# All fp32 products of a tile behind the down projection, scores one tile ahead, and the last head pair's rows in three parts

## What was changed

On TensorE, a tile was: hidden products, scores and transpose of unit i, down projection, output and increment products of unit i - 1. It becomes: hidden products, down projection, scores and transpose of unit i + 1, output and increment products of unit i. The first scores of a step are issued ahead of the last down projection of the step before. VectorE's order in a tile becomes gate, mask, state sums, low part of x, low part of the gated tile, scan, whole turns, reciprocal, in all tiles of these steps; tiles 1 and 2 had an order of their own, and the state sums of unit 0 stood ahead of the gate. The scans and reciprocals run one unit further ahead. GpSimd does its two pairs of products in two places, and ScalarE splits q in the third tile of four. The last pair's rows of x are copied out and split in three separate steps, each with its own semaphore count.

```diff
@@ -24,7 +24,7 @@
 SLOTS1, SLOTS2, OWN = 6, 4, 2
 PARTS2 = TILES2 * W2COLS // W1COLS
 QUAD = 32
-EARLY = (1, 2)
+XHI = PAIRS - 1 + KT
 SCW = 2 * CHUNK
 ATW = SCW + ROWS
 INC_AT = slice(384, 384 + PAIR_E)
@@ -307,15 +307,17 @@
             def step(c, s, attend, prepare_next):
                 for i in range(TILES1):
                     t = TILES1 * c + i
-                    g = i // 4 + 1
-                    if attend and i % 4 == 2 and g > 1 and (g < PAIRS or prepare_next):
-                        decay_qk(c + 1 + g // PAIRS, g % PAIRS)
+                    g = i // BATCH + 1
+                    group = (c + 1 + g // PAIRS, g % PAIRS)
+                    ahead = attend and (g < PAIRS or prepare_next)
+                    if ahead and i % BATCH == 1:
+                        mul_inverse(*group)
                     if i:
                         pool.wait_ge(S["whole_done"], t + 1)
                         wait(pool, "cos_done", t)
                         nc.gpsimd.tensor_tensor(frac[:], turns[:], whole[:], ALU.subtract).then_inc(S["frac_done"], 1)
-                    if attend and i == 2:
-                        decay_qk(c + 1, 1)
+                    if ahead and i % BATCH == 0:
+                        mul_decay(*group)
             over_steps(pool, step)
 
             with pool.Fori(0, STEPS - 1) as t:
@@ -338,15 +340,14 @@
 
             def x_high(a, p, s):
 
-
-                g = PAIRS * a + p
-                act.wait_ge(S["y_done"], BATCH * (g + 1))
-                if p < KT:
-                    nc.scalar.activation(x_hi[0:PAIR_E, s, p], y_ps[0:PAIR_E], ACT.Copy).then_inc(S["xhi_done"], 1)
-                else:
-                    for j in range(KT):
-                        last = nc.scalar.activation(x_hi[PAIR_E:P, s, j], y_ps[QUAD * j:QUAD * (j + 1)], ACT.Copy)
-                    last.then_inc(S["xhi_done"], 1)
+                act.wait_ge(S["y_done"], BATCH * (PAIRS * a + p + 1))
+                nc.scalar.activation(x_hi[0:PAIR_E, s, p], y_ps[0:PAIR_E], ACT.Copy).then_inc(S["xhi_done"], 1)
+
+            def x_high_quad(a, j, s):
+
+                act.wait_ge(S["y_done"], UNITS * (a + 1))
+                nc.scalar.activation(x_hi[PAIR_E:P, s, j], y_ps[QUAD * j:QUAD * (j + 1)],
+                                     ACT.Copy).then_inc(S["xhi_done"], 1)
 
             def high_weights(k):
                 at = slice(k * W1COLS, (k + 1) * W1COLS)
@@ -383,7 +384,8 @@
                 if u % BATCH == 2:
                     split_queries((u // BATCH + 1) // PAIRS, (u // BATCH + 1) % PAIRS)
                 high_weights(u)
-            x_high(0, PAIRS - 1, 0)
+            for j in range(KT):
+                x_high_quad(0, j, 0)
             first_state(UNITS - 1)
 
             def g_high(t, i):
@@ -400,21 +402,21 @@
             def step(c, s, attend, prepare_next):
                 for i in range(TILES1):
                     t = TILES1 * c + i
-                    late = not attend or i in EARLY
-                    if i and not late:
-                        g_high(t - 1, i - 1)
-                    if attend and i % 4 == 1 and i > 4:
-                        x_high(c + 1, i // 4 - 1, 1 - s)
-                    if attend and i == 0:
+                    if attend:
+                        if i and i % BATCH == 0:
+                            x_high(c + 1, i // BATCH - 1, 1 - s)
                         mid_state(c + 1, i)
+                        if i:
+                            g_high(t - 1, i - 1)
                     act.wait_ge(S["h_done"], t + 1)
                     wait(act, "cos_done", t)
 
                     nc.scalar.activation(turns[:], h_ps[i % 2][:], ACT.Copy, scale=INV_TURN,
                                          bias=0.25).then_inc(S["turns_done"], 1)
-                    if attend and i:
-                        mid_state(c + 1, i)
-                    if i and late:
+                    g = i // BATCH + 1
+                    if attend and i % BATCH == 2 and (g < PAIRS or prepare_next):
+                        split_queries(c + 1 + g // PAIRS, g % PAIRS)
+                    if i and not attend:
                         g_high(t - 1, i - 1)
                     if not attend and 0 <= i - 3 < PARTS2:
                         k = i - 3
@@ -427,12 +429,13 @@
                     nc.scalar.activation(cosine[:], frac[:], ACT.Sin, scale=TURN).then_inc(S["cos_done"], 1)
                     if not attend and i == 2:
                         split_high(0, 0)
-                    g = i // 4 + 1
-                    if attend and i % 4 == 3 and (g < PAIRS or prepare_next):
-                        split_queries(c + 1 + g // PAIRS, g % PAIRS)
-                g_high(TILES1 * c + TILES1 - 1, TILES1 - 1)
+                t = TILES1 * c + TILES1 - 1
                 if attend:
-                    x_high(c + 1, PAIRS - 1, 1 - s)
+                    x_high_quad(c + 1, 0, 1 - s)
+                g_high(t, TILES1 - 1)
+                if attend:
+                    for j in range(1, KT):
+                        x_high_quad(c + 1, j, 1 - s)
                 act.wait_ge(S["acc_done"], TILES1 * (c + 1))
                 wait(act, "spilled", 16 * c)
                 for j in range(KT):
@@ -539,16 +542,16 @@
                                             ALU.add).then_inc(S["state_done"], 1)
 
             def x_low(a, p, s):
-                g = PAIRS * a + p
-                dve.wait_ge(S["xhi_done"], g + 1)
-                if p < KT:
-                    last = nc.vector.tensor_tensor(x_lo[0:PAIR_E, s, p], y_ps[0:PAIR_E],
-                                                   x_hi[0:PAIR_E, s, p].bitcast(fp32), ALU.subtract)
-                else:
-                    for j in range(KT):
-                        last = nc.vector.tensor_tensor(x_lo[PAIR_E:P, s, j], y_ps[QUAD * j:QUAD * (j + 1)],
-                                                       x_hi[PAIR_E:P, s, j].bitcast(fp32), ALU.subtract)
-                last.then_inc(S["xlo_done"], 1)
+                dve.wait_ge(S["xhi_done"], XHI * a + p + 1)
+                nc.vector.tensor_tensor(x_lo[0:PAIR_E, s, p], y_ps[0:PAIR_E],
+                                        x_hi[0:PAIR_E, s, p].bitcast(fp32), ALU.subtract).then_inc(S["xlo_done"], 1)
+
+            def x_low_quad(a, j, s):
+                dve.wait_ge(S["xhi_done"], XHI * a + PAIRS + j)
+                last = nc.vector.tensor_tensor(x_lo[PAIR_E:P, s, j], y_ps[QUAD * j:QUAD * (j + 1)],
+                                               x_hi[PAIR_E:P, s, j].bitcast(fp32), ALU.subtract)
+                if j == KT - 1:
+                    last.then_inc(S["xlo_done"], 1)
 
             def low_weights(k):
                 at = slice(k * W1COLS, (k + 1) * W1COLS)
@@ -584,7 +587,10 @@
                     x_low(0, u // BATCH - 1, 0)
                 inverse(g // PAIRS, g % PAIRS, b, g // PAIRS)
                 low_weights(u)
-            x_low(0, PAIRS - 1, 0)
+            for j in range(KT):
+                x_low_quad(0, j, 0)
+            scan(1, 1, 2)
+            inverse(1, 1, 2, 1)
 
             def gate(t, i):
 
@@ -621,37 +627,30 @@
                             nc.vector.tensor_tensor(frac[:], turns[:], whole[:],
                                                     ALU.subtract).then_inc(S["frac_done"], 1)
 
-                    g, b = (i + 2) // BATCH + 1, (i + 2) % BATCH
+                    g, b = (i + 3) // BATCH + 1, (i + 3) % BATCH
                     nxt = (c + 1 + g // PAIRS, g % PAIRS, b)
                     ahead = attend and (g < PAIRS or prepare_next)
 
-                    if attend and i == 0:
-                        mask_scores(c + 1, 0)
-                    if attend and i == 1:
-                        new_state(c + 1, 0)
                     if not attend and i not in (1, TILES1 - 1):
                         whole_turns()
                     if i:
                         gate(t - 1, i - 1)
                     if not attend and i in (1, TILES1 - 1):
                         whole_turns()
-                    if attend and i > 2:
-                        new_state(c + 1, i - 2)
-                    if attend and i in EARLY:
-                        whole_turns()
+                    if attend:
                         mask_scores(c + 1, i)
+                        if i:
+                            new_state(c + 1, i - 1)
+                        if i and i % BATCH == 0:
+                            x_low(c + 1, i // BATCH - 1, 1 - s)
                     if i:
                         g_low(t - 1, i - 1)
                     if not attend and i == 3:
                         split_low(0, 0)
-                    if attend and i % 4 == 1 and i > 4:
-                        x_low(c + 1, i // 4 - 1, 1 - s)
                     if ahead:
                         scan(*nxt)
-                    if attend and i not in EARLY:
+                    if attend:
                         whole_turns()
-                        if i:
```

(36 more changed lines are left out.)

## The program it belongs to

```python
# attention with a decaying state: B, H, S, D = 4, 8, 768, 48
for t in range(S):
    state = alpha[:, :, t, :, None] * state + einsum('bhd,bhe->bhde', k[:, :, t], v[:, :, t])
    y[:, :, t] = einsum('bhd,bhde->bhe', q[:, :, t], state)
x = y.transpose(0, 2, 1, 3).reshape(3072, 384)
h = x @ w_in                      # 384 x 2048
x = (h * cos(h)) @ w_out          # 2048 x 384
h = max(x @ w1, x @ w2, x @ w3)   # 384 x 768 each
out = h @ w_out2                  # 768 x 384
```

## The kernel as it stood

| what | value |
|---|---|
| time, median of 3 (range) | 924.17 us (923.84 to 926.9) |
| the profiled execution: its time, its span | 927.42 us, 925.5 us |
| TensorE matmul, busy | 871.7 us, 94% of the span |
| VectorE, busy | 562.3 us, 61% |
| ScalarE, busy | 340.3 us, 37% |
| GpSimd, busy | 194.5 us, 21% |
| granted TensorE clock, mean | 0.969 |
| the five steps with attention beside the MLP | about 75 to 550 us of the span |
| the chain that ended last, by engine | PE 82%, DVE 9%, issue 4%, ACT 2% |

### Profiler output for the unedited kernel

The page is one execution under the profiler, slowest core; times in us unless marked ns, Lnnn a source line. Parts: engine busy times, 40 slices in busy tenths (PEclk is TensorE's granted clock), DMA queues, the critical chain, the costliest instruction groups (busy, mean ns, idle before and its releaser), DMA issues.

```text
span 925.5 us, 13033 instructions
## 1 busy us (share of the span) xinstructions
PE 871.7 (94%) x4156; PEld 716.9 (77%) x4156; DVE 562.3 (61%) x1109; ACT 340.3 (37%) x622; POOL 194.5 (21%) x201
## 2 busy tenths in 40 slices
PE   2668999999999999999999999999999999999998
PEld 2546888778877888788778877878888888888887
DVE  7987788778778887888788546653233233323322
ACT  2553444444454445344544446542121121112111
POOL 3232333233314331433133313220000000000000
PEclk9657999999999999999999999999999999999999
DMA  7731011211121112111211201302001000100000
GB/s 214 203 99 34 19 40 39 73 40 39 39 75 39 39 39 73 39 39 39 73 33 51 72 35 35 90 14 73 30 35 35 35 35 34 34 34 0 0 35 35
DMA packets 13772, 47.17 MB, mean 51 GB/s; under 512 B 1968, under 2 KB 2480, under 8 KB 13712
## 3 DMA queue, kind: packets, MB, share of 16 engines
q1 hardware_dynamic: 12992, 42.47, 16.5%
q0 software_dynamic: 720, 3.93, 1.0%
HBM read 36.96 MB, written 9.44 MB: 50 GB/s over the span
## 4 chain that ended last, share of the span: by engine, by line
PE 82%; DVE 9%; issue 4%; ACT 2%; POOL 1%; DMA 1%; DVEq 0%; SPq 0%; ACTq 0%; POOLq 0%
PE h_ps L754 11%; PE h_ps L756 10%; PE h_ps L755 10%; PE acc_pair L754 5%; PE acc_pair L756 4%; PE acc_pair L755 4%; PE score L756 4%; PE score L755 4%; PE score L754 4%; PE score L719 4%; PE acc_last L754 2%; PE acc_last L755 2%; PE acc_last L756 2%; PE y_ps L733 2%; PE y_ps L734 2%
## 5 line engine op out<-in xcount | busy, mean ns | idle before, releaser
L316 POOL TENSOR_TENSOR turns<-turns,whole 128x512 f32<-128x512 f32 x90 | 115.9, 1288 | 380.8 <-DVE whole L616 380.8
L754 PE MATMUL h_ps<-x_hi,w_hi 128*128 128x512 f32 x450 | 185.4, 412 | 3.0 <-DVE gated L594 2.2
L756 PE MATMUL h_ps<-x_lo,w_hi 128*128 128x512 f32 x450 | 178.6, 397 | 0.0
L755 PE MATMUL h_ps<-x_hi,w_lo 128*128 128x512 f32 x450 | 178.3, 396 | 0.0
L427 ACT ACTIVATE cosine<-turns 128x512 f32<-128x512 f32 x96 | 60.3, 629 | 133.5 <-POOL turns L316 126.1
L754 PEld LDWEIGHTS h_ps<-x_hi,w_hi 128*128 128x128 f32 x450 | 85.2, 189 | 23.5 <-DVE gated L594 4.3
L756 PEld LDWEIGHTS h_ps<-x_lo,w_hi 128*128 128x128 f32 x450 | 84.9, 189 | 20.4
L600 DVE TENSOR_TENSOR g_lo<-gated,g_hi 128x512 fp32r<-128x512 f32 x96 | 77.4, 807 | 37.3 <-ACT g_hi L393 37.0
L755 PEld LDWEIGHTS h_ps<-x_hi,w_lo 128*128 128x128 f32 x450 | 85.2, 189 | 15.6
L719 PE MATMUL score<-q_split,k_dec 112*128 112x256 f32 x192 | 67.2, 434 | 28.6 <-ACT q_split L373 13.7
L393 ACT ACTIVATE g_hi<-gated 128x512 fp32r<-128x512 f32 x96 | 60.6, 631 | 89.6 <-DVE gated L594 89.1
(11 more groups left out here) (118 smaller groups left out, 1542.2 us busy)
## 6 DMA issues: line engine op xcount, KB each, us to landing
raw<-qka SPq DMA_DIRECT2D x46, 288.0 KB, 5.0
v_pad<-val SPq DMA_DIRECT2D x24, 288.0 KB, 3.1
block_out<-x SPq DMA_DIRECT2D x6, 768.0 KB, 3.8
x_in<-block_out SPq DMA_DIRECT2D x6, 768.0 KB, 4.2
raw<-wb SPq DMA_DIRECT2D x12, 384.0 KB, 3.1
out<-raw POOLq DMA_DIRECT2D x5, 768.0 KB, 3.5
stage_own<-wa SPq DMA_DIRECT2D x6, 384.0 KB, 3.9
x<-wa SPq DMA_DIRECT2D x6, 384.0 KB, 3.8
```

The source lines that it names most:

```text
L316: nc.gpsimd.tensor_tensor(frac[:], turns[:], whole[:], ALU.subtract).then_inc(S["frac_done"], 1)
L754: mm(ps, w_hi[:, w_at], xh, start=first, stop=False)
L755: mm(ps, w_lo[:, w_at], xh, start=False, stop=False)
L756: return mm(ps, w_hi[:, w_at], xl, start=False, stop=final)
```

## Expected

TensorE was taken to bound the kernel, only its waits, clock and product-kind changes giving time: 924.2 - 1 - 2.5 - 10.7 - 4 + 6 - 3 = 909, with unforeseen waiting 911 us, range 904 to 919.

## On the chip

New time over old: 0.985, so faster.

| what | before | after |
|---|---|---|
| time, median | 924.0 us | 910.49 us (909.81 to 910.9, 4 executions) |
| the profiled execution: its time, its span | 927.42 us, 925.5 us | 910.33 us, 908.7 us |
| TensorE matmul, busy | 871.7 us | 862.0 us |
| VectorE, busy | 562.3 us | 527.4 us |
| granted TensorE clock, mean | 0.969 | 0.994 |

The ratio is 0.985 (95% interval 0.983 to 0.987). The profiled execution of before was 3.4 us slower than its median, so two traces that lie 17 us apart stand for 13.5 us of measured time.

A forecast was written before the change was run, and what follows sets the result against it.

The forecast's parts named there:

- Grouping the fp32 products: TensorE, attention tiles: the 80 regroupings of product kinds give 0 to 3 us, 1 in the sum.
- The long waits: Scores waiting for VectorE's state sums in tile 3 of each step: five waits gone, 10.7 us gained.
- the clock: TensorE clock falling beside the long wait: 1.7 us in such a slice, not in each step, 4 us gained.
- The short waits: Steady tiles: scores after the down projection find their state ready; 2.5 us of TensorE gained.
- The new wait in tile 1: Scores of unit 2 wait for unit 0's state sums behind gate and mask: 1.2 us a step, 6 lost.
- waiting unforeseen: Allowance on the whole kernel, not placed: raises the sum from 909 to 911 us.
- The three parts of the last pair: Step boundary and prologue: with scores issued before the step's end, waits for x_lo and gate go, 3 us gained.
- The rival, order on VectorE alone: Follow-up's rival: tiles 1 and 2's special VectorE order made the wait; without it under 0.5 us, total 912 to 917.

## Looking back

### Why the prediction was right

The prediction was 911 us with a range of 904 to 919; the measured median is 910.49 us against 924.0 before, ratio 0.985 (0.983 to 0.987).

**The main cause.** The change moves the scores of the next unit from straight behind the hidden products to behind the down projection, one tile ahead. Before, they waited for VectorE's state sums five times for 10.7 us, and TensorE's products behind four of the five ran at half clock (the 512-column products start 0.43 us apart instead of 0.23), which cost 1.57 us each in the profiled execution: the tile with a wait of 2.08 us took 7.95 us where the clock stayed up, and 9.52 us where it fell. After, those waits are gone and no product behind a wait in the steps runs at the lower clock (six at 72 to 74 us, at the very start, do, as nine did before). With the scores, outputs and increments kept together and a tile ahead, but put in front of the down projection, 2.1 us earlier, the kernel took 926.2 us, ratio 1.000 (0.998 to 1.002) to the kernel before, with 17.3 us of waits for the same sums and four falls of the clock. Without those 2.1 us of slack nothing is left of the gain; three of the waits in that kernel also held a late load, told below.

Why the long wait falls in tile 3 can be read from the trace of before, though no run tests it alone. The down projection runs two tiles behind, so tiles 0 and 1 of a step have none, and TensorE's hidden products of tiles 0, 1 and 2 begin 3.0 and 3.1 us apart (169.36, 172.35 and 175.48), against 5.61 us in a steady tile. VectorE's work in a tile is not shorter there: its gates began 4.5 and 5.3 us apart (174.74, 179.23, 184.51). TensorE ran ahead of it and met it at the first scores whose state sums stood behind such a gate.

Two stretches of the kernel before show the clock's part; they lie alike around the wait of two steps (us, then PE, PEld, DVE, ACT and POOL busy with counts of instructions, PEclk, DMA share, GB/s):

```profile
180.00:190.00 10.00, 7.92 (x34) 6.10 (x33) 8.90 (x16) 3.95 (x8) 5.79 (x6) 0.83 0.00 0
276.66:286.66 10.00, 7.92 (x44) 6.38 (x43) 8.92 (x17) 3.95 (x8) 5.79 (x6) 1.00 0.00 0
```

Both hold a wait of 2.08 us, the same work on the other engines and the same TensorE busy time, 7.92 us. In the first 34 products began, in the second 44: the clock column (0.83 and 1.00) tells them apart, and the busy time hides it.

**Grouping the fp32 products gives little.** The prediction put it at 1 us, from joined and separate groups whose times add up. Measured: a clean tile went from 5.61 to 5.59 us, 1.1 us in all. With the scores moved in among the down projection's products, so that the group is split but the slack mostly kept, a tile took 5.60 to 5.61 us. That kernel lost 5 us of the gain (ratio 0.990 against 0.985), 2.2 of them in longer waits (10.3 us instead of 8.1) and 1.6 in one fall of the clock; about 1 us is left for the grouping.

**The long waits and the clock.** The waits were taken at 10.7 us, which is what they were worth. The clock was put at 4 us and was worth 6.3 in the profiled execution: four falls of 1.57 us, where the prediction had counted on fewer. The short waits were put at 2.5 us and measured 3.7. That execution was 3.4 us slower than the median of its kernel, and how many falls a median one has was not looked into, so the clock's share of the 13.5 us is not known as well as the waits'.

**The new wait in tile 1 was forecast, and over-sized.** It was put at 1.2 us a step, since the state sums of unit 0 now follow gate and mask; measured 0.80 us in four steps and 0.89 in one, 4.1 us instead of 6. In the step looked at, the gate began 5.0 us after the step's first hidden product (168.87 and 163.85), against 5.4 us before (174.74 and 169.36), as no state sums stood ahead of it; the prediction had counted on 5.2 (174.6). The wait did not make the clock fall, as forecast.

Moving those sums back ahead of the gate, in a kernel whose late load was mended too, took the scores' wait away and set another of 0.3 to 0.4 us at the outputs, for the masked scores: 907.9 us (ratio 0.982) against 907.0 (0.979) without. So naming the sums was right for the order as it stands, but they were not a cost that could be had back by themselves.

**What the sum did not have.** In tile 2 of three of the five steps the scores wait another 1.18 to 1.55 us, which lengthened those tiles by 4.8 us together. The prediction had only 2 us of waiting unforeseen for it. The changed order runs the scans one unit further ahead, so a scan in tile 1 needs a load that was queued behind the store of the step's output, and that store waits for the step's end. The scan waited 1.9 to 2.3 us for it, and whole turns, fraction, cosine, gate and state sums all came later by that. With the load queued ahead of the store the three waits vanished and the kernel took 907.0 us, ratio 0.979 (0.977 to 0.980) against 0.985. That this was missed and the total still hit is partly luck: in the two traces the clock and the short waits gave 3.5 us more than forecast, the wait in tile 1 took 2 us less, and the late load took 4.8.

**The three parts of the last pair show no gain of their own.** The prediction took 3 us for them, the other waits near the step boundary and the start together. The traces give 3.7: four waits of 0.26 us for the gate in tile 2 went (1.0), the last tiles of the five steps and the start of the step without attention became 2.5 us shorter, and the first down projection ends only 0.6 us later, though the new wait of 0.80 us in tile 1 now lies ahead of it (0.2). The outputs of unit 1, another 0.8 us, now stand ahead of it too, so the start gained more than that 0.2. But the longest wait that the prediction named there, 1.17 us for the gate in the step without attention, stayed at 1.16. And the three parts were not what gained: with the rows in one piece TensorE waited 4.9 us at the step ends, yet that kernel's ratio is 0.984 against 0.985, since starting each step 0.8 us sooner leads straight into the late load. Whether they are worth something once the load is mended was not run.

**The rival, order on VectorE alone, falls.** With the kernel before, given the plain order in its tiles 1 and 2 and TensorE's order unchanged, the waits were 11.6 us and the time 926.0 us (ratio 1.003, 1.000 to 1.005). VectorE's busy time fell by 35 us with the change (562.3 to 527.4), and that is no gain in itself. In tiles 1 and 2 of the kernel before, the low part of the gated tile took 1.64 and 1.54 us instead of 0.69 while GpSimd took the fraction, and in tile 2 the two scans took 0.83 and 0.78 us instead of 0.28 and 0.26 beside GpSimd's products. The Trainium skill, "SBUF — State Buffer", section "SBUF: two separate sides", says that VectorE operations with two inputs in that memory and GpSimd operations that read it exclude one another for a whole instruction; the 1.64 us beside GpSimd's 1.29 us operation agrees. But with the plain order that operation was back at 0.69 us in both tiles, nothing on VectorE was slowed in tile 2, where it sat idle for 0.74 us ahead of the gate, and the wait was 2.3 us all the same. Taking that slowdown away does not take the wait away.

### What to carry to other kernels

When a product waits for a short operation of another engine, look for the place in the issuing engine's own order where the result has long been there, here behind nine large products, 2.1 us later, before trying to speed up the other engine. A wait costs what follows it too: compare instruction counts at equal busy time and read the granted clock of that stretch. And where an order is moved ahead, follow each input to its queue: an operation one unit earlier may now stand behind a transfer that was never in its way.

### What the runs showed of the hardware

- In the kernel before, four of five waits of 2.08 to 2.33 us of a nearly saturated TensorE were followed by products at half clock, which cost 1.57 us each, and one of 2.08 us was not. Waits of 0.8 to 1.55 us in the steps of the changed kernel were followed by none; with the group ahead of the down projection one of 1.8 us was, with the group split waits of 1.9 and 2.0 us were not, and in the kernel before with the plain order one of five waits of 2.3 us was not. The length of the wait alone doesn't settle it.
- Changing between fp32 and fp32r products costs next to nothing: 0.01 to 0.02 us a tile for one change and back.
- At one place, between two rounds of the loop over steps, TensorE stood for 1.1 to 3.7 us with nothing in the profile to wait for, and VectorE beside it in some kernels (2.3 us after, 3.3 with the load first). The length changed from kernel to kernel (on TensorE 1.5 before, 1.6 after, 3.2 with the load first). The cause is open.
